# An expert tile's outputs one tile later, in an attention, expert and gated-layer kernel

**Profiler page.** One profiled execution on the slowest core, in us unless ns is written; L12 is line 12 of the kernel. 1 busy time (PEld: TensorE's weight loads), 2 busy tenths in 40 slices (PEclk: granted clock), 3 DMA queues, 4 the chain that ended last, 5 costly groups with the idle time before them and its releaser, 6 DMA issues.

```text
span 929.0 us, 15679 instructions
## 1 busy us (share of the span) xinstructions
PE 899.2 (97%) x5332; PEld 806.3 (87%) x5333; DVE 476.4 (51%) x906; ACT 276.3 (30%) x568; POOL 327.6 (35%) x278
## 2 busy tenths in 40 slices
PE   6898999989999999999999999999999999999997
PEld 6897998978888888888888998898898898899886
DVE  7698899974555544545436315414604612632430
ACT  2232323212233232324244224225214313422220
POOL 4479688847756835476600010010010000001001
PEclk9799999999999999999999999999999999999999
DMA  8456344337747838666610000100000100000000
GB/s 304 161 190 244 117 158 149 122 100 227 253 126 243 291 120 252 213 223 192 205 43 35 10 25 0 34 34 0 34 25 8 34 17 17 0 8 26 1 3 32
DMA packets 39822, 99.29 MB, mean 107 GB/s; under 512 B 5736, under 2 KB 21392, under 8 KB 39792
## 3 DMA queue, kind: packets, MB, share of 16 engines
q0 software_dynamic: 19920, 56.07, 18.1%
q1 hardware_dynamic: 19872, 42.84, 14.3%
HBM read 82.55 MB, written 16.34 MB: 106 GB/s over the span
## 4 chain that ended last, share of the span: by engine, by line
issue 42%; PE 40%; POOL 8%; DVE 7%; DMA 1%; ACT 1%; POOLq 0%; DVEq 0%; ACTq 0%; SPq 0%
PE bank L1216 12%; PE bank L1064 6%; PE bank L1066 6%; PE bank L1065 6%; PE bank L1223 3%; POOL out L570 2%; POOL x_sorted L507 2%; DVE RT L753 1%; PE bank L1170 1%; DVE As L841 1%; POOL Kh L491 1%; PE bank L1193 1%; POOL rku L498 1%; PE bank L1148 1%; DMA x_sorted<-Yb,slot_u 1%
## 5 line engine op out<-in xcount | busy, mean ns | idle before, releaser
L570 POOL DMA_INDIRECT out<-Ob,tok_u x24 | 23.1, 964 | 442.3 <-ACT Ob L701 442.3
L1064 PE MATMUL bank<-XFH,GU_high 128*128 128x512 f32 x396 | 154.1, 389 | 0.0
L1066 PE MATMUL bank<-XFH,GU_low 128*128 128x512 f32 x396 | 154.1, 389 | 0.0
L1065 PE MATMUL bank<-XFL,GU_high 128*128 128x512 f32 x396 | 154.1, 389 | 0.0
L1036 DVE TENSOR_TENSOR tt<-bank,hf 128x512 f32<-128x512 f32 x72 | 49.8, 691 | 146.2 <-ACT hf L687 146.2
L1064 PE MATMUL bank<-WOH,HTH 128*128 128x384 f32 x288 | 98.2, 341 | 0.0
L1066 PE MATMUL bank<-WOH,HTL 128*128 128x384 f32 x288 | 96.6, 335 | 0.0
L1065 PE MATMUL bank<-WOL,HTH 128*128 128x384 f32 x288 | 96.3, 334 | 0.0
L472 POOL TENSOR_TENSOR W_low<-W_raw,W_high 128x1536 fp32r<-128x1536 f32 (+2 forms) x24 | 84.8, 3538 | 24.9 <-DMA W_high<-in_moe_w 23.8
L689 ACT CAST HTH<-hf 128x512 fp32r<-128x512 f32 x72 | 44.7, 621 | 155.8 <-DVE hf L1042 155.8
L1064 PEld LDWEIGHTS bank<-XFH,GU_high 128*128 128x128 f32 x396 | 74.3, 188 | 15.5
(11 more groups left out here) (217 smaller groups left out, 1819.1 us busy)
## 6 DMA issues: line engine op xcount, KB each, us to landing
tok<-in_rkv SPq DMA_DIRECT2D x26, 576.0 KB, 4.1
W_raw<-in_moe_w POOLq DMA_DIRECT2D x12, 768.0 KB, 13.0
W_high<-in_moe_w POOLq DMA_DIRECT2D x12, 768.0 KB, 14.8
Rt<-in_r_t SPq DMA_DIRECT2D x26, 256.0 KB, 4.5
W_raw<-in_moe_w POOLq DMA_DIRECT2D x6, 1024.0 KB, 7.9
W_high<-in_moe_w POOLq DMA_DIRECT2D x6, 1024.0 KB, 10.0
xr<-x_sorted SPq DMA_DIRECT2D x28, 192.0 KB
y_sorted<-y_out SPq DMA_DIRECT2D x27, 192.0 KB, 4.2
```

The lines of the kernel that those rows point to most:

```text
L570: pool.indirect_dma_start(out=out, out_offset=bass.IndirectOffsetOnAxis(ap=tok_u[:, row_tile:row_tile + 1], axis=0), in_=Ob[:, t % 2, :], ...
L1064: pe.matmul(dst, lh, rh, start=first, stop=False)
L1065: pe.matmul(dst, lh, rl, start=False, stop=False)
L1066: return pe.matmul(dst, ll, rh, start=False, stop=last)
```

**Timings so far.**

| what | value |
|---|---|
| time, median of 3 runs | 928.97 us (927.84 to 933.21) |
| profiled execution, its own time | 930.56 us |
| its span | 929.0 us |
| granted TensorE clock, mean | 0.988 of full speed |
| TensorE busy | 899.2 us, 97% of the span |
| VectorE, ScalarE, GpSimd busy | 476.4, 276.3, 327.6 us |
| DMA | 99.29 MB, mean 107 GB/s |

**Task.**

```python
x = attention(r, k, v, w, u)                        # 3072 tokens x 384
xn = x / (np.linalg.norm(x, axis=-1, keepdims=True) + 1e-06)
en = expert_emb / (np.linalg.norm(expert_emb, axis=-1, keepdims=True) + 1e-06)
expert_idx = np.argmax(xn @ en.T / tau, axis=1)     # 8 experts
for e in range(E):
    mask = expert_idx == e
    h = np.maximum(x[mask] @ w1[e], 0.0)            # 384 -> 1024
    out[mask] = gate_w[mask, None] * (h @ w2[e])    # 1024 -> 384
# then, over all tokens (384 -> 1536 -> 384):
rms = np.sqrt(np.mean(x * x, axis=-1, keepdims=True) + 1e-06)
xn = x / rms * rms_g
g = xn @ w_gate
return (g * (1.0 / (1.0 + np.exp(-g))) * (xn @ w_val)) @ w_out
```

**Patch.** The outputs of tile j-1 are computed behind the hidden rows of tile j. The eight transposes of a tile stand together at the end of its turn. The weights of both places are one tensor, addressed by a register that holds the parity, and the branch with its two copies of the tile is gone. ScalarE, VectorE and the queue that stores the results take the new order. At the handover to the gated layer, the transposes of its first chunk come by column blocks, ahead of the last tile's outputs, and twelve filler transposes are left out. A further line makes every expert count at least one tile. Unchanged are GpSimd's loads and the counts that they wait for.

```diff
--- before.py
+++ after.py
@@ -75,12 +75,14 @@
 
         W_high, W_low, W_raw, par_at = [], [], [], []
         W1N, WN = DC * F1, DC * F1 + FC1 * DM
+
+        weights_at = at
+        (W_both,), at = region(weights_at, ("W_both", [P, 2, 2 * WN], F32R))
         for p in range(2):
-            par_at.append(at)
-            got, at = region(at, (f"W_high{p}", [P, WN], F32R), (f"W_low{p}", [P, WN], F32R))
-            W_high.append(got[0])
-            W_low.append(got[1])
-            W_raw.append(region(at - 4 * WN, (f"W_raw{p}", [P, WN], F32))[0][0])
+            par_at.append(weights_at + 8 * WN * p)
+            W_high.append(W_both[:, p, 0:WN])
+            W_low.append(W_both[:, p, WN:2 * WN])
+            W_raw.append(region(par_at[p] + 4 * WN, (f"W_raw{p}", [P, WN], F32))[0][0])
 
         def w1_of(t):
             return t[:, 0:W1N].rearrange("p (c n) -> p c n", n=F1)
@@ -183,7 +185,9 @@
 
         QUARTERS, T_BANK = 4, (4, 5, 0, 1)
         QW = F1 // QUARTERS
-        FIRST_BANK = (4, 5, 6, 1)
+        FIRST_BANK = (2, 3, 6)
+
+        FIRST_STEP = (1,) * (DC - 1) + (B - DC + 1,)
         s_w = sem("s_w")
         s_setup = sem("s_setup")
         s_emb = sem("s_emb")
...
@@ -382,7 +388,7 @@
 
             def tile(j, piece):
                 next_tile(j)
-                store(j - 1)
+                store(j - 2)
 
             def load_chunk(c):
 
@@ -403,14 +409,16 @@
             total = all_tiles(sp)
             sp.wait_ge(s_crow, 1)
             next_tile(0)
-            with sp.Fori(1, B + E + 4) as j:
+            next_tile(1)
+            with sp.Fori(2, B + E + 5) as j:
                 tile(j, None)
             first_chunk()
-            with sp.Fori(B + E + 4, NT) as j:
+            with sp.Fori(B + E + 5, NT) as j:
                 tile(j, None)
             with sp.Fori(NT, ST - 1) as j:
                 with sp.If(j < total):
                     tile(j, None)
+            store(total - 2)
             store(total - 1)
             wait_alone(sp, s_ys, 16 * total + 32)
             with sp.Fori(1, CH) as c:
...
@@ -558,6 +570,7 @@
                     split_expert(2 * ep + i + 2, i)
             done = pool.value_load(tb_i[0:1, E - 1:E], min_val=0, max_val=ST)
             wait_alone(pool, s_ym, done + 1)
+            pool.sem_inc(s_even, 1)
             wo_v = w_out.rearrange("(c p) n -> p c n", p=P)
             split_pieces(0, E - 2, [(wo_v[:, a:a + 3, :], WO_raw[:, a:a + 3, :], WOH[:, a:a + 3, :],
                               WOL[:, a:a + 3, :]) for a in range(0, FC2, 3)], s_woi, s_wo)
@@ -640,21 +653,28 @@
                 act.wait_ge(s_xp, j + 1)
                 act.copy(XTH[:, :, :], cut(bank[6], DC, P)).then_inc(s_xh, 1)
 
-            rows_high(0)
-
-            def tile(j, piece):
+            def hidden_high(j):
                 for k in range(QUARTERS):
                     act.wait_ge(s_ht, QUARTERS * j + k + 1)
                     act.copy(hTH[:, 2 * k:2 * k + 2, :], cut(bank[T_BANK[k]], 2, P)).then_inc(s_hh, 1)
-                    if k == 1:
-                        rows_high(j + 1)
+
+            def results(j):
+                wait_alone(act, s_ym, j + 2)
+                wait_alone(act, s_ys, 16 * j + 16)
+                act.copy(y_out[:, bass.ds(j % 2, 1), :], bank[7][:, 0:DM].unsqueeze(1)).then_inc(s_yo, 1)
+
+            rows_high(0)
+            rows_high(1)
+            hidden_high(0)
+
+            def tile(j, piece):
+                rows_high(j + 1)
                 if piece is not None:
                     act.wait_ge(s_gur, 32)
                     cols = bass.ds(GU_N // GU_SLICES * piece, GU_N // GU_SLICES)
                     act.copy(GU_high[:, cols], GU_raw[:, cols]).then_inc(s_guh, 1)
-                act.wait_ge(s_ym, j + 2)
-                act.wait_ge(s_ys, 16 * j + 16)
-                act.copy(y_out[:, bass.ds(j % 2, 1), :], bank[7][:, 0:DM].unsqueeze(1)).then_inc(s_yo, 1)
+                results(j - 1)
+                hidden_high(j)
 
             def squares(c, b):
                 wait_alone(act, s_sf, B * c + b + 1)
@@ -674,10 +694,13 @@
                 for b in range(B):
                     squares(0, b)
 
-            expert_tiles(act, tile, {NT - 3: first_squares, NT - 2: lambda: roots(0)})
-            act.wait_ge(s_we, E)
-            for b in range(B):
-                high_rows(0, b, FIRST_BANK[b])
+            total = expert_tiles(act, tile, {NT - 3: first_squares, NT - 2: lambda: roots(0)}, 1)
+
+            act.wait_ge(s_even, 1)
+            for d in range(DC):
+                act.wait_ge(s_ft, 1 + sum(FIRST_STEP[:d + 1]))
+                act.copy(XFH[:, d, :], bank[FIRST_BANK[d]][:, :]).then_inc(s_fh, FIRST_STEP[d])
+            results(total - 1)
 
             def chunk(c, more):
                 for f in range(FC2):
...
@@ -956,24 +980,23 @@
             rows_low(0)
 
             def tile(j, piece):
-                for q in range(2):
-                    dve.wait_ge(s_h, 2 * j + q + 1)
-                    quarters = (2 * q, 2 * q + 1)
-                    for k in quarters:
-                        dve.tensor_scalar(hr[:, k * QW:(k + 1) * QW],
-                                          bank[2 + q][:, k % 2 * QW:(k % 2 + 1) * QW], 0.0, None,
-                                          ALU.max).then_inc(s_hr, 1)
-                    for k in quarters:
-                        dve.wait_ge(s_hh, QUARTERS * j + k + 1)
-                        two = slice(2 * k, 2 * k + 2)
-                        dve.tensor_tensor(hTL[:, two, :], cut(bank[T_BANK[k]], 2, P), hTH[:, two, :],
-                                          ALU.subtract).then_inc(s_hl, 1)
+                for k in range(QUARTERS):
+                    if k % 2 == 0:
+                        dve.wait_ge(s_h, 2 * j + k // 2 + 1)
+                    dve.tensor_scalar(hr[:, k * QW:(k + 1) * QW],
+                                      bank[2 + k // 2][:, k % 2 * QW:(k % 2 + 1) * QW], 0.0, None,
+                                      ALU.max).then_inc(s_hr, 1)
                 rows_low(j + 1)
                 if piece is not None:
                     dve.wait_ge(s_guh, piece + 1)
                     cols = bass.ds(GU_N // GU_SLICES * piece, GU_N // GU_SLICES)
                     dve.tensor_tensor(GU_low[:, cols], GU_raw[:, cols], GU_high[:, cols],
                                       ALU.subtract).then_inc(s_gul, 1)
+                for k in range(QUARTERS):
+                    dve.wait_ge(s_hh, QUARTERS * j + k + 1)
+                    two = slice(2 * k, 2 * k + 2)
+                    dve.tensor_tensor(hTL[:, two, :], cut(bank[T_BANK[k]], 2, P), hTH[:, two, :],
+                                      ALU.subtract).then_inc(s_hl, 1)
 
             def factors(c):
 
@@ -1022,8 +1045,11 @@
                 rows(0, started[0])
 
             expert_tiles(dve, tile, {NT - 2: first_factors, NT - 1: first_rows})
-            for b in range(B):
-                low_rows(0, b, FIRST_BANK[b])
+            for d in range(DC):
+                dve.wait_ge(s_fh, sum(FIRST_STEP[:d + 1]))
+                dve.tensor_tensor(XFL[:, d, :], bank[FIRST_BANK[d]][:, :], XFH[:, d, :],
+                                  ALU.subtract).then_inc(s_fl, FIRST_STEP[d])
+
             def hidden_low(n, f):
                 dve.wait_ge(s_hth, n + 1)
                 dve.tensor_tensor(HTL[:, f, :], hf[:, f % 2, :], HTH[:, f, :], ALU.subtract)\
@@ -1204,66 +1230,64 @@
             keep_warm(14)
             pe.wait_ge(s_lgc, 1)
 
-            def tile(j, par):
-                half = F1 // 2
-
-                def hidden(q, first, end):
-
-                    cols = slice(q * half, (q + 1) * half)
-                    for n in range(first, end):
+            half = F1 // 2
+
+            def parity(j):
+
+                return pe.value_load(te_i[0:1, bass.ds(j, 1)], min_val=0, max_val=E) % 2
+
+            def weights(par, low, at, n):
+                at += WN if low else 0
+                return W_both[:, bass.ds(par, 1), at:at + n].rearrange("p a n -> p (a n)")
+
+            def hidden(j):
+                par = parity(j)
+
+                pe.wait_ge(s_go, j + 1)
+                pe.wait_ge(s_xl, j + 1)
+                for q in range(2):
+                    for n in range(3 * DC):
                         d = n // 3
-                        x_, w_ = ((XTH, W1H), (XTH, W1L), (XTL, W1H))[n % 3]
-                        mm = pe.matmul(bank[2 + q][:, :], x_[:, d, :], w_[par][:, d, cols],
+                        x_, low = ((XTH, False), (XTH, True), (XTL, False))[n % 3]
+                        mm = pe.matmul(bank[2 + q][:, :], x_[:, d, :], weights(par, low, d * F1 + q * half, half),
                                        start=(n == 0), stop=(n == 3 * DC - 1))
-                    return mm
-
-                def hidden_transposes(k):
+                    mm.then_inc(s_h, 1)
+                row_tile(j + 1)
+
+            def hidden_transposes(j):
+                for k in range(QUARTERS):
```

(81 more changed lines are left out.)

**Effect.** New time over old: 1.0266, so slower.

The kernel became slower: 954.59 us, the median of 4 runs (952.68 to 958.37), against 930.03 us for the kernel before in 4 runs (927.84 to 933.21). The ratio is 1.0266, with a 95% interval of 1.0238 to 1.0294. The profiled execution has a span of 951.1 us against 929.0, so the profiles hold 22.1 us of the difference. The execution profiled after the change is the shortest of its four, and 2.5 us of the 24.6 us between the medians stand in no profile.

A forecast was written before the change was run, and what follows sets the result against it. TensorE was taken to bound the expert stage. From 929 us, less 4.5 of gain, plus 16 of waits for weights, plus 2 for the clock, came 942.5; predicted 943 us, range 933 to 954.

The forecast's parts named there:

- the later release of the weights' place: Expert stage: GpSimd's load starts 8.8 us later against slack near 3.6 us; three waits of 5 to 6 us, some 16 us.
- the term for the clock: Expert stage: idle TensorE may lose granted clock, 0 to 6 us, taken as 2 us.
- The gain: Handover fillers and gap, plus some 2 us from transposes no longer alternating and the squares' wait: about 4.5 us less.
- The handover: Before the gated layer: twelve filler transposes, 1.31 us, and most of the 1.32 us in front of them would go.
- The rival with the register's arithmetic: TensorE's matmuls: computing each address from a register pushes the time upward; no size and no chance given.
- The way to the other side: Expert stage: weight loads run faster than traced, no stall remains, only the gain counts: 924.5 us; faster given 0.08.

**Why the prediction was wrong in its range, and right in its cause.**

The prediction said slower, at 943 us with a range of 933 to 954 us. Measured were 954.59 us, just above the range.

**The main cause is the later release of the weights' place, and it was forecast.** GpSimd may load the weights of expert e+2 only when the outputs of the last tile of expert e are done. The change moved these outputs behind the hidden product of the next expert's first tile, and so the load starts some 8.8 us later, where a three-tile expert takes 29 us. The slack in the three places was 3.0, 2.8 and 5.1 us; the prediction took 3.6 us, because it counted to the next release and not to the hidden product that needs the weights. In the chain of the profile before that product starts 2.8 us behind the end of the load at 405.21:

```profile
408.01 2.80 PE bank L1216 x12
```

Behind the loads that fall into the three-tile experts TensorE stood still for 5.66, 4.62 and 6.10 us, 16.4 us in all; the forecast was three waits of 5 to 6 us, some 16 us. That the sum came so close is in part luck: from the slacks alone the waits come to 5.8, 6.0 and 3.7 us, and the loads then took 0.6 and 1.9 us less and 1.1 us more than before. The proof is a pair of runs. The kernel before with nothing changed but GpSimd's release, one tile later, took 964.7 us, with three such waits, 17.0 us in all. The changed kernel with the first-layer half of the weights released by the hidden product took 934.81 us, a ratio of 1.0073 to the kernel before in place of 1.0266, and TensorE's waits for the weights fell from 17.2 to 6.1 us.

**The step that failed was the term for the clock.** The sum (929 us, less 4.5 of gain, plus 16 of waits, plus 2 for the clock) took 2 us, out of a range of 0 to 6, for the granted clock that idle TensorE might lose. It measured 6.4 us, above the top of that range: behind each of the three waits the hidden product took 6.0 to 6.6 us where it takes 4.20 us, at a granted clock of 0.65 to 0.73 of full speed over the stretch, a mix of the levels of 1.2 and 2.4 GHz. The Trainium skill (TensorE: Matmul & The Clock Gate, Part 1) says that a gate sets this clock by how busy the engine has been recently; the traces agree. With 20 matmuls of 512 columns run in each wait, two of the three products came back to 4.46 and 4.20 us; the one left, with 1.93 us idle behind its fillers, took 6.01 us at a clock of 0.73. No wait of that length stood in the expert stage of the profile before, so the term had no row of its own there, and the 2 us were a guess on the low side.

**The gain was overrated too.** It was put at 4.5 us. The two profiled executions differ by 22.1 us, so beside the waits and the clock it was 16.4 + 6.4 - 22.1 = 0.7 us. These two terms, 4.4 us too little for the clock and 3.8 us too much for the gain, make up nearly all of the 8.6 us by which the 22.1 exceed the forecast 13.5. The handover gave 1.8 us and not the 2.6 us of the sum: from the last engine work of the tiles to the gated layer it was 4.13 us, and it is 6.54 us, in which 24 output matmuls of 4.24 us now stand. The tile went from 9.68 to 9.64 us, some 1 us in all, and a wait of 0.5 us behind ScalarE's squares for the gated layer is gone. But the sum left out how the new order begins: the first two turns have one product of outputs between them and are too short to hide the loads of rows. In the profile after, TensorE waits there for SyncE's go, for the rows of the third tile, and for its own issue:

```profile
210.88 0.73 PE L1252 MATMUL bank<-W_both,XTH 128*128 x2 [0.78 <-SPq L379]
...
216.41 0.55 PE L1219 MATMUL bank<-ident,xr 128*128 128x128 f32 x3 [1.06 <-DMA xr<-x_sorted]
217.44 0.44 PE L1090 MATMUL bank<-W_both,hTH 128*128 x1 [0.47 <-issue]
```

The third hidden product starts at 222.81 us, 18.5 us behind the first at 204.35. The work between them is 2 x (4.20 + 0.33 + 0.87) + 4.24 = 15.0 us, so 3.4 us went there, where the old order lost 0.3 us in its first two tiles.

**The rival with the register's arithmetic** was named as a push upward without a price. With the register addresses in place of the branch, in the old order, the kernel took 935.76 us, a ratio of 1.0047 (1.0022 to 1.0072): some 4 us, 0.13 us a tile, which stands at the start of a tile's hidden product (2.94 to 2.97 us for 12 matmuls in place of 2.80). In the changed kernel no such cost is to be seen, for its tile of 9.64 us is shorter than the old one. Why the old order shows it and the new one hides it was not tried.

**The way to the other side**, loads that run faster and leave no wait, did not come: the loads took 23.6 to 25.1 us in place of 24 to 25.5 us.

**What to carry to other kernels.**

Before a product is moved to a later turn, list who waits for its end besides its readers: here GpSimd waited for it to refill a weight buffer, and a delay of 8.8 us met a slack of 3 to 5 us. A buffer that is read in two steps can be released in two steps, by its first reader and its second, and then the order may change at little cost; here the kernel was still 0.7% slower than before, so the new order gained nothing even so. When a wait of several us is to be priced for TensorE, count the clock on top of it: here 16.4 us of waits brought 6.4 us of slow matmuls.

**What the runs showed of the hardware that was not expected.**

- In one execution, forty transposes in a wait (4.53 us, without a gap) with 2.13 us idle behind them did not keep the hidden product fast: it took 6.03 us, at a clock of 0.73. Twenty matmuls of 512 columns with 1.10 us idle behind them did (4.46 us), and with 1.93 us they did not (6.01 us). Yet without fillers waits of 1.99 and 2.81 us left the clock at 1.00 in the run with the weights released in halves (934.81 us); why is open.
- Addressing the moving operand by a register in place of a branch cost 0.13 us a tile in one order of TensorE's program (9.81 against 9.68 us) and nothing that can be seen in another (9.64 us).
- With GpSimd's loads of weights moved one tile later in the kernel before, the rows of one tile were waited for 5.2 us, with the DMA share at 1.16 to 1.19; the first loads of the gated layer lay there too, and which of them did it was not separated.
